# Two chained expert layers after attention: y copied ahead of the W2 half, and the halves of a tile exchanged

## What was changed

`step` on VectorE copies y first and then fills the right half of W2. Positions within a tile are flipped by 64 (`bitwise_xor GRAIN`), so that the first grain of each pair lies on the right half, and the table places that `left_expert` and `right_slot` read are exchanged. A ring place is released when the left halves of its expert are done (`tab_left`) and its right copies are made. The first W2 matrix is loaded once x is stored, ahead of the wait for the gathered x. The copy of the second layer's input to `out` no longer waits for the second tables. In the routing the sums of the gate come earlier, the cut gates behind the row numbers, and filler matmuls are redistributed.

```diff
-        def fill_right(eng, copy, k, m, t, filled, free=None):
-            place = t * PER_TILE + 1
+        def right_slot(eng, k, m, t):
+            place = t * PER_TILE
             ...
             expert = eng.value_load(tab_grain[m][0:1, at], min_val=0, max_val=E - 1)
-            slot = eng.snap(ring_slot(k, m, expert))
-            if free is not None:
-                eng.wait_ge(*free)
+            return expert, eng.snap(ring_slot(k, m, expert))
+
+        def fill_right(eng, copy, k, m, expert, slot, filled):
             for part in range(PARTS):
                 eng.wait_ge(w_loaded[k][part], expert * 16 + (E * m + 1) * 16)
                 ...
@@ SyncE, load_matrix
-                if tiles is not None:
-                    sp.wait_ge(used, tiles + START)
+                if free is not None:
+                    left_done, left_tiles, right_copied, right_tiles = free
+                    sp.wait_ge(left_done, left_tiles + START)
+                    sp.sem_inc(settled, 1)
+                    sp.wait_ge(right_copied, right_tiles * PARTS)
                     sp.sem_inc(settled, 1)
...
+            sp.wait_ge(x_stored, 16 * 4 * H)
+            load_matrix(SECOND, 0, 0)
             sp.wait_ge(x_loaded_[0], 16)
-            load_matrix(SECOND, 0, 0)
...
-            sp.wait_ge(tables_ready, 1)
+            sp.wait_ge(released_ready, 1)
...
-            sp.wait_ge(tables_ready, 2)
-            sp.wait_ge(x_loaded_[1], 16)
             sp.wait_ge(y_stored_[0], rest * 16 + 32)
             sp.dma_start(out, x_dram[1]).then_inc(out_filled, 16)
+            sp.wait_ge(released_ready, 2)
+            sp.wait_ge(x_loaded_[1], 16)
@@ TensorE, routing and steps
+            def keep_briefly(at):
+                pe.matmul(bank(at, P), whole[:], before[:], start=True, stop=True, skip_group_check=True)
...
-                keep_busy(8, HID_BANK + 1)
+                keep_busy((8, 6)[m], HID_BANK + 1)
...
-                keep_busy(15, HID_BANK + 1)
+                keep_busy(17, HID_BANK + 1)
...
+                    if t % PLACED == PLACED - 1:
+                        keep_briefly(HID_BANK + 1)
                 mm.then_inc(rows_found, 1)
+                keep_busy(5, HID_BANK + 1)
                 pe.wait_ge(gates_cut, m + 1)
...
-                keep_busy(12, HID_BANK + 1)
+                keep_busy(9, HID_BANK + 1)
...
                 def left_expert(t):
-                    place = t * PER_TILE
+                    place = t * PER_TILE + 1
...
                 if m == 0:
+                    keep_busy(2, HID_BANK + 1)
                     turn_y(rest + 1)
+                    keep_busy(2, HID_BANK + 1)
                     next_logits()
@@ VectorE, routing
+                dve.wait_ge(exp_ready, m + 1)
+                ... (r_sum, EPS and reciprocal moved up to here, ahead of the wait for pos_ready)
                 dve.wait_ge(pos_ready, m + 1)
...
-                link(nc.vector.tensor_scalar(of(r_inside), of(r_whole), P - 1, None, ALU.bitwise_and))
+                link(nc.vector.tensor_scalar(of(r_inside), of(r_whole), P - 1, GRAIN, ALU.bitwise_and, ALU.bitwise_xor))
...
+                ... (rows_in is written ahead of the products r_ids[1:3], after which gates_cut rises)
...
+                link(nc.vector.tensor_copy(r_ends[:], r_endc[:]))
+                link(nc.vector.tensor_scalar(tab_left[m][:], r_ends[0:1, :], SHIFT, None, ALU.logical_shift_right))
+                nc.vector.tensor_copy(tab_left[m][:, E - 1:E], r_tiles[0:1, E - 1:E]).then_inc(released_ready, 1)
@@ VectorE, steps
                 def step(t):
-                    fill_right(dve, nc.vector.tensor_copy, SECOND, m, t + 1, w2_right_[m], (y_done_[m], t + (START + 1)))
+                    following = right_slot(dve, SECOND, m, t + 1)
                     copy_y(m, t)
+                    fill_right(dve, nc.vector.tensor_copy, SECOND, m, *following, w2_right_[m])
```

More of the change, by code:

```diff
@@ L100, in build @@
         tab_done = [sb(f"tab_done{m}", [1, E], I32) for m in range(2)]
+        tab_left = [sb(f"tab_left{m}", [1, E], I32) for m in range(2)]
         tab_grain = [sb(f"tab_grain{m}", [1, NTAB], I32) for m in range(2)]
@@ L204, in build @@
         rows_found, gates_found = sem("rows_found"), sem("gates_found")
-        tables_ready, rows_in_ready, rows_ready = sem("tables_ready"), sem("rows_in_ready"), sem("rows_ready")
+        tables_ready, released_ready = sem("tables_ready"), sem("released_ready")
+        rows_in_ready, rows_ready = sem("rows_in_ready"), sem("rows_ready")
         x_stored = sem("x_stored")
@@ L377, in load_v, with load_matrix @@
                              v[head_index(h)].rearrange("o p b t d -> (o p) (b t d)")).then_inc(v_loaded[par], 16)
-            def load_matrix(k, m, e, used=None, tiles=None):
+            def load_matrix(k, m, e, free=None):
                 row = slice(e, e + 1) if isinstance(e, int) else bass.ds(e, 1)
@@ L396, in done_through @@
                 at = slice(e, e + 1) if isinstance(e, int) else bass.ds(e, 1)
-                return sp.value_load(tab_done[m][0:1, at], min_val=0, max_val=NSLOT)
+                return (sp.value_load(tab_left[m][0:1, at], min_val=0, max_val=NSLOT),
+                        sp.value_load(tab_done[m][0:1, at], min_val=1, max_val=NSLOT))
             def load_first(m, e, used_m, before):
-                load_matrix(FIRST, m, e, hidden_done_[used_m], done_through(used_m, before))
+                left, right = done_through(used_m, before)
+                load_matrix(FIRST, m, e, (hidden_done_[used_m], left, w1_right_[used_m], right))
             def load_second(m, e, used_m, before):
-                load_matrix(SECOND, m, e, y_done_[used_m], done_through(used_m, before))
+                left, right = done_through(used_m, before)
+                load_matrix(SECOND, m, e, (y_done_[used_m], left, w2_right_[used_m], right))
             for b in range(B):
@@ L1116, in step @@
                     if not isinstance(t, int):
-                        fill_right(act, nc.scalar.copy, FIRST, m, t + 1, w1_right_[m])
+                        fill_right(act, nc.scalar.copy, FIRST, m, *right_slot(act, FIRST, m, t + 1), w1_right_[m])
                     copy_hidden(t)
@@ L1340, in _ @@
                                                  ALU.mult, ALU.add))
+                dve.wait_ge(exp_ready, m + 1)
+                reduce(of(r_sum), of(r_exp), ALU.add)
+                link(nc.vector.tensor_scalar(of(r_sum), of(r_sum), EPS, None, ALU.add))
+                link(nc.vector.reciprocal(of(gate), of(r_sum)))
                 dve.wait_ge(pos_ready, m + 1)
@@ L1373, in _ @@
                                             ).then_inc(placed, 1)
[L1374 to L1377, removed]
+                link(nc.vector.memset(rows_in[m][:, NSLOT:NSLOT + 2], 0.0))
                 link(nc.vector.tensor_copy(r_gcut[:, 0, 0:n], of(gate)))
                 tt(r_gcut[:, 1, 0:n], of(gate), r_gcut[:, 0, 0:n].bitcast(F32), ALU.subtract)
+                dve.wait_ge(rows_found, m + 1)
+                found = psum[:, 7, 0:NSLOT]
+                nc.vector.tensor_scalar(rows_in[m][:, 0:NSLOT], found, -1.0, 0.0, ALU.add, ALU.max).then_inc(rows_in_ready, 1)
                 for i in range(2):
@@ L1383, in _ @@
                 last.then_inc(gates_cut, 1)
[L1385 to L1388, removed]
                 tt(r_sq[:], bc(r_nt[:].unsqueeze(1), [P, E, E]), upto[:], ALU.mult)
@@ L1402, in _ @@
                 dve.wait_ge(x_stored, 16 * 4 * H)
-                fill_right(dve, nc.vector.tensor_copy, FIRST, m, 0, w1_right_[m])
+                fill_right(dve, nc.vector.tensor_copy, FIRST, m, *right_slot(dve, FIRST, m, 0), w1_right_[m])
                 if m == 0:
@@ L1423, in step @@
                         next_logits(t)
-                fill_right(dve, nc.vector.tensor_copy, FIRST, m, 1, w1_right_[m], (hidden_done_[m], START + 1))
-                fill_right(dve, nc.vector.tensor_copy, SECOND, m, 0, w2_right_[m])
+                following = right_slot(dve, FIRST, m, 1)
+                own = right_slot(dve, SECOND, m, 0)
+                dve.wait_ge(hidden_done_[m], START + 1)
+                fill_right(dve, nc.vector.tensor_copy, FIRST, m, *following, w1_right_[m])
+                fill_right(dve, nc.vector.tensor_copy, SECOND, m, *own, w2_right_[m])
                 step(0)
```

## What the kernel has to compute

```python
def _moe_ref(x, w_gate, w1, w2, capacity):
    N, D = x.shape                      # 1152, 512
    E = w_gate.shape[1]                 # 8 experts, w1 512 x 1024, w2 1024 x 512
    logits = x @ w_gate
    expert_idx = np.argmax(logits, axis=1)
    ...
    gate_w = probs[np.arange(N), expert_idx]
    ...                                 # pos: place of a token in its expert, keep: below capacity (288)
    h = np.maximum(np.einsum('ecd,edf->ecf', disp, w1), 0.0)
    y = np.einsum('ecf,efd->ecd', h, w2)
    for i in range(N):
        if keep[i]:
            out[i] = gate_w[i] * y[expert_idx[i], pos[i]]

def _moe2_ref(x, w_skip, w_gate, w1, w2):
    do_compute = x @ w_skip > 0
    out = x.copy()
    xc = x[do_compute]
    ...                                 # argmax expert and gate_w as above, no capacity
    for e in range(E):
        mask = e_idx == e
        h = np.maximum(xc[mask] @ w1[e], 0.0)
        y[mask] = gate_w[mask, None] * (h @ w2[e])
    out[do_compute] = xc + y
```

## Where the time went without the edit

| | |
|---|---|
| median of 3 runs | 652.67 us (651.04 to 656.55) |
| profiled execution | 655.43 us, span 653.6 us |
| busy: PE / DVE / ACT / POOL | 604.8 / 314.8 / 266.9 / 185.6 us |
| granted TensorE clock, mean | 0.964 |
| chain that ended last | PE 77%, DMA 11%, DVE 4% |

### Its profile

How to read it: one execution, slowest core, us unless ns; L and a number is a source line. 1 busy time by engine, 2 the same in 40 slices (tenths; PEclk the granted TensorE clock), 3 DMA queues, 4 the chain that set the end, 5 groups by cost and what they waited for, 6 DMA issues and landing times.

```text
span 653.6 us, 12256 instructions
## 1 busy us (share of the span) xinstructions
PE 604.8 (93%) x3604; PEld 351.5 (54%) x3605; DVE 314.8 (48%) x666; ACT 266.9 (41%) x439; POOL 185.6 (28%) x166
## 2 busy tenths in 40 slices
PE   7749999999999999988999998999788999899985
PEld 6628777777777777766333333333284333333321
DVE  5325666666665757554355555556573120222210
ACT  4524556565565656510533333331102433343310
POOL 4281734445262640001111221222101122222222
PEclk9888999999999999997999999999778999999998
DMA  4786354353626261005999489544309788741111
GB/s 108 165 293 144 96 106 118 83 137 61 141 60 159 53 227 69 21 18 191 417 382 399 154 326 367 189 176 165 142 23 316 286 300 315 274 172 41 42 49 42
DMA packets 42635, 111.58 MB, mean 171 GB/s; under 512 B 16020, under 2 KB 16020, under 8 KB 41536
## 3 DMA queue, kind: packets, MB, share of 16 engines
q1 hardware_dynamic: 38528, 99.03, 47.3%
q0 software_dynamic: 4080, 12.22, 5.4%
HBM read 102.68 MB, written 12.06 MB: 176 GB/s over the span
## 4 chain that ended last, share of the span: by engine, by line
PE 77%; DMA 11%; DVE 4%; issue 3%; POOL 2%; SPq 1%; ACT 1%; DVEq 0%; POOLq 0%
PE psum L904 34%; PE psum L688 13%; PE psum L702 10%; PE psum L736 8%; DMA w2ring<-in_moe_w_dram 5%; PE psum L891 3%; DMA xraw<-moe_in,rows_in 3%; PE psum L764 2%; DMA qraw<-in_q_dram 2%; PE psum L822 1%; PE psum L748 1%; PE psum L732 1%; POOL KT L332 1%; ACT probs L988 1%; PE psum L906 1%
## 5 line engine op out<-in xcount | busy, mean ns | idle before, releaser
L904 PE MATMUL psum<-w2ring,HT 128*64 x304 | 138.7, 610 | 12.2 <-DVE orow L1293 5.9
L906 PE MATMUL psum<-wright,HT 128*64 128x512 f32 x304 | 138.8, 611 | 0.0
L904 PE MATMUL psum<-w1ring,XT 128*64 x304 | 134.5, 595 | 2.0 <-ACT XT L1095 1.8
L906 PE MATMUL psum<-wright,XT 128*64 128x512 f32 x304 | 134.5, 595 | 0.0
L1150 DVE TENSOR_SCALAR_CACHE_REDUCE probs<-psum 128x1152 f32<-128x1152 f32 x72 | 97.5, 1357 | 75.0 <-PE psum L688 75.0
L317 DVE COPY wright<-w2ring 128x1024 f32 x76 | 48.7, 693 | 165.2 <-PE psum L906 125.7
L688 PE MATMUL psum<-KT,QT 128*128 128x384 f32 x480 | 105.2, 358 | 12.9 <-POOL QT L338 9.6
L988 ACT ACTIVATE probs<-probs,nmax 128x1152 f32<-128x1152 f32 x72 | 90.7, 1260 | 47.0 <-DVE probs L1150 47.0
L688 PEld LDWEIGHTS psum<-KT,QT 128*128 128x128 f32 x480 | 83.3, 195 | 25.0 <-POOL QT L338 10.1
L904 PEld LDWEIGHTS psum<-w2ring,HT 128*64 128x64 f32 x304 | 41.1, 140 | 94.6 <-issue 94.6
L702 PE MATMUL psum<-ident,probs 128*128 128x128 f32 x648 | 82.2, 275 | 3.3 <-ACT probs L988 2.9
(11 more groups left out here) (165 smaller groups left out, 614.9 us busy)
## 6 DMA issues: line engine op xcount, KB each, us to landing
w1ring<-in_moe_w_dram SPq DMA_DIRECT2D x64, 512.0 KB, 8.5
w2ring<-in_moe_w_dram SPq DMA_DIRECT2D x64, 512.0 KB
qraw<-in_q_dram SPq DMA_DIRECT2D x30, 288.0 KB, 7.5
kraw<-in_k_dram SPq DMA_DIRECT2D x14, 576.0 KB, 7.0
V<-in_v_dram SPq DMA_DIRECT2D x8, 576.0 KB, 3.8
moe_in<-zero SPq DMA_DIRECT2D x9, 256.0 KB, 3.0
wnext<-in_next_w_dram SPq DMA_DIRECT2D x1, 2304.0 KB, 16.6
out_dram<-moe_in SPq DMA_DIRECT2D x1, 2304.0 KB, 9.6
```

Source lines behind the costliest of these rows:

```text
L904: pe.matmul(psum[0:GRAIN, b, :], lhs[:, c * P:c * P + GRAIN], left, start=first, stop=last, skip_group_check=True)
L906: return pe.matmul(psum[GRAIN:P, b, :], lhs[:, c * P + GRAIN:(c + 1) * P], wright[k][:, cols], start=first, stop=last, skip_group_check=True)
```

## A guess before measuring

TensorE was taken to bound the expert stages, winnable time being its waits. Terms of 3.8, 4, 4 and 1 us summed to 12.8 us less, giving 640 us, range 634 to 648 us.

## Timing with the edit

Run time went down by 2.7%.

The changed kernel took 635.94 us (median of 4 runs, 635.21 to 637.34) where the kernel before took 653.96 us on the same chip: ratio 0.9728, 95% interval 0.968 to 0.9777. A later comparison on another occasion gave 637.89 against 653.81 us, ratio 0.9752 (0.9719 to 0.9785). So it is 16 to 18 us faster; 12.7 us had been forecast.

A forecast was written before the change was run, and what follows sets the result against it.

The forecast's parts named there:

- waits ahead of the last y product of either layer: At the end of both layers: with y copied first, the product starts behind one W2 piece; 1.9 us per layer, 3.8 us.
- two waits inside the layers: Inside the layers, 4.6 us of waits: only the product's last quarter needs the late W2 piece, ring places free sooner; 4 us.
- lower clock behind the end waits: Behind the long waits, clock 0.50 from 462 to 466 us: waits of about 1.3 us no longer cause it; 4 us, both layers.
- copy to the output and the gathers: Copying the output base during the second routing takes its traffic out of the 8.43 us gather; W1 loads may intrude; 1 us.
- routing and fillers: In the routing stages, the order of gate work and filler matmuls moves either way by less than 1 us; counted as nothing.

## Review

### Why the prediction was right, and why its sum was short

Main cause: TensorE was the bound of the expert stages, and VectorE had copied the right half of the next W2 matrix before it copied y, while the next y product needed both: four waits of TensorE, 11.1 us, the two at the ends of the layers followed by a stretch at half the clock. With the two copies exchanged alone the kernel took 642.77 us instead of 654.37 us, 11.6 of the 16 to 18 us. The rest came from the routing part, in which filler matmuls are placed so that TensorE's clock mostly stays up: it alone gave 651.03 us instead of 654.37 us, and both parts together 638.89 us where the full change took 637.89 us and the kernel before 653.81 us.

Term by term, in us of the profiled executions (653.6 and 633.5 us):

| term of the sum | forecast | measured |
|---|---|---|
| waits ahead of the last y product of either layer | 3.8 | 3.9 (3.2 to 0.9, 3.3 to 1.7) |
| two waits inside the layers | 4 | 4.7 (the waits 4.6) |
| lower clock behind the end waits | 4 | 4.6 (2.8 and 1.8) |
| copy to the output and the gathers | 1 | 1.2 |
| routing and fillers | 0 | 5.4 |
| attention and start of layer 1 | 0 | 0.3 |
| sum | 12.8 | 20.1 |

The 4.7 and 5.4 us are what is left of the stages when the other term is taken off: 8.6 less 3.9 us from the first to the last y product of both layers, and 8.2 less 2.8 us from the last y product of layer 1 to layer 2.

- **The waits for y.** Right, in mechanism and size. The forecast held that the pieces of W2 arrive faster (0.63 us each) than they are used, so that the product may start on the first. In the changed trace it starts 0.9 and 1.7 us after TensorE has turned the hidden rows, while VectorE goes on copying pieces, and runs without a gap.
- **Two remedies of the waits inside the layers.** The forecast named the order of the copies and the sooner release of ring places, and priced them together, without saying that each is enough. With y ahead and the old halves and the old release in the changed kernel the time was 636.31 us, no different from the full change; with y behind, the new halves and the new release the waits inside stayed away as well and only those at the ends of the layers, 3.2 and 3.3 us, came back (644.03 us). They are one gain with two keys; whether the second key is the release alone or needs the exchanged halves was not tried.
- **The clock behind a wait.** Right. The kernel before had its last y product of layer 1 at a granted clock of 0.50 in the stretch behind a wait of 3.2 us, matmul pairs at 0.84 us instead of 0.42 us. With fillers in that wait, and the wait as long as ever, the product took 7.13 us instead of 9.91 us, and the kernel 651.08 us instead of 654.37 us. The two levels are 1.2 and 2.4 GHz; "TensorE: Matmul & The Clock Gate" in the Trainium skill, section "What's actually happening", says that the lower is the idle state and that recent activity sets the level. By that page's sentence filling a wait should be worth as much as shortening it as far as the clock goes, and this run agrees.
- **The routing: the term that failed.** The forecast said that the order of the gate work and of the filler matmuls moves the time by less than 1 us and counted nothing. It measured 5.4 us. What it left out is the clock. I had looked at waits only, and behind one of 1.0 us TensorE was busy there, with 14 gate matmuls in 3.17 us and 12 fillers (24 matmuls) in 5.47 us at the lower clock, ahead of the turning of the first x, and the chain of waits of the kernel before ran through both. In the changed kernel, at the full clock, the gate matmuls take 1.71 us and 9 fillers (18 matmuls) 2.25 us. With the old fillers put back in the changed kernel both were slow again (3.16 and 5.47 us) and the stage from the last y product to the next layer took 31.51 us instead of 26.17 us. The new order on VectorE by itself showed no gain in that stage; the new fillers without it were not tried.
- **The copy to the output.** Its 1 us (1.2 us measured) was about right by luck: what it costs hangs on its place relative to one gather. In the kernel with y ahead and the routing part only, it went out 1.4 us ahead of the gather of the second tile; that gather took 10.23 us and TensorE waited 3.2 us for it. In the changed kernel with the copy moved to 1.8 us behind the gather nothing was lost (634.30 us). A W2 load followed the gather by 0.05 us in the first and by 4.0 us in the second, and no run separates the two. In the kernel before, the gather was issued 5 us behind the copy and took 8.43 us; with the routing part alone it was issued 1.4 us behind the copy and took 10.22 us, and the stage from the first hidden product to the first y product of layer 2 grew from 18.80 to 20.89 us. That is 2.1 us of what the routing part won, given back.
- **Why the medians moved by 18 and 16 us and the profiled executions by 20.** The profiled execution of the kernel before was one of its longer runs (655.43 us with a median of 652.67). And the fillers do not always hold the clock: of the ten timed executions of the changed kernel, four had a mean clock of 0.985 or 0.986 and took 633.91 to 635.93 us, six had 0.975 to 0.979 and took 635.95 to 639.48 us. Among the profiled executions with the new fillers six of nine kept the clock through the gate matmuls, three did not (3.15 us for them instead of 1.71 us); with the old ones none of four did.

What is left open: whether the short matmuls among the placing ones do anything, which of the other fillers holds the clock, and why it fell in three executions of the same fillers. Gaps of TensorE ahead of the gate matmuls are not the whole of it: with y ahead, the new fillers and the old halves TensorE was busy without a gap from 474 to 478 us, and the clock granted there was 0.75, in the changed kernel 1.00. The early load of the first W2 matrix was never tried alone.

### What to carry to other kernels

Where one engine makes two things that another waits for together, let it make first the one that cannot be used in parts, and the one that comes in pieces last: the consumer then starts on the first piece. When pricing a stage without waits, read the granted clock of that stretch too, and ask whether filler work at the lower clock lies ahead of real work in the same engine's order. And look for two remedies of one wait before adding their gains: each may be enough.

### What the runs showed that was not expected

- The clock was low in a stretch in which TensorE hardly stood idle: 8.96 of 10 us busy from 485 to 495 us in the kernel before, at a granted clock of 0.57, behind 4 us in which it was busy for 2.38 us and no wait was longer than about 1 us. Filling the long wait 25 us ahead of it did not change that (gate matmuls 3.17 us again); placing the fillers of the routing otherwise did, in six of nine profiled executions.
- A gather of one tile's rows took 3.76 us at the start of layer 1 of the kernel before, with no load beside it, and 10.23 us in the kernel with y ahead and the routing part, where a copy of 2.4 MB had been issued 1.4 us before it and a load of 2 MB followed it at once. With the copy issued 1.8 us after it and the load 4.0 us after it TensorE did not wait.
